# A fused attention and two-layer kernel: a sixth chunk of the gated unit by seven products, and another order of a unit's products

## The diff under test

Chunk 8 moves from the ordinary list to that of seven products. The last two products of a unit (7 and 4) now come right behind product 1 of the next unit, ahead of its products 6 and 5; VectorE takes the sums that belong to them ahead of the next unit's X and Y sums instead of behind them. The order of a unit's stretch on TensorE was 1, 6, 5, (7, 4 of the unit before), 2, 3 and is now 1, (7, 4 of the unit before), 6, 5, 2, 3. The split of chunk 2's weights into high and low, and that of chunk 3's sums, move to earlier places in the lists of ScalarE and GpSimd, and two of the sums of chunk 3's weights move from step 4 to step 0 on VectorE. Since the chunk behind the list SEVEN now has an odd number, its split buffers are chosen by a new function.

```diff
--- before.py
+++ after.py
@@ -80,8 +80,8 @@
 
 
 
-SEVEN = range(3, 8)
-CONV = (0, 1, 2, 8, 9, 10, 11)
+SEVEN = range(3, 9)
+CONV = (0, 1, 2, 9, 10, 11)
 AFTER = SEVEN[-1] + 1
 SEVEN_UNITS = 2 * len(SEVEN)
 
@@ -548,6 +548,10 @@
             return FIRST_F1.index((f, blk)) if f < 2 else NBLK * conv(f) + blk
 
 
+        def split_at(f):
+            return f % 2 if f < SEVEN[0] else (f - AFTER) % 2
+
+
         def seven(u):
             return SEVEN[0] + u // 2, u % 2
 
@@ -895,9 +899,10 @@
                 pool.wait_ge(x_scaled, p + 1)
                 nc.gpsimd.tensor_tensor(x_lo[x_own], own[:], f32(x_hi[x_own]), ALU.subtract).then_inc(x_done, 1)
 
-            def gv_lo_part(f, a):
+            def gv_lo_part(f):
+                a = split_at(f)
                 pool.wait_ge(gv_hi_done, conv(f))
-                nc.gpsimd.tensor_tensor(gv_lo[a][:], gv_raw[a][:], f32(gv_hi[a][:]), ALU.subtract).then_inc(gv_split, 1)
+                nc.gpsimd.tensor_tensor(gv_lo[a][:], gv_raw[f % 2][:], f32(gv_hi[a][:]), ALU.subtract).then_inc(gv_split, 1)
 
             chunk0 = [x[:].rearrange("p a c n -> p (a c) n") for x in (gv_raw0, gv_hi0, gv_lo0)]
 
@@ -950,7 +955,7 @@
             sum_q(1)
             for p in range(NHEAD // 2):
                 pair_of_heads(p)
-            gv_lo_part(1, 1)
+            gv_lo_part(1)
 
 
             def st_lo_part(n, j, nth):
@@ -1031,9 +1036,9 @@
                 ins.then_inc(w2_split, 1)
 
             sw_sums_13(SEVEN[0])
+            gv_lo_part(2)
 
             pool.wait_ge(st_summed, 8)
-            gv_lo_part(2, 0)
             for nth, (n, j) in enumerate(ST_ORDER):
                 if nth == 2:
                     sw_lo_raw(SEVEN[0])
@@ -1053,12 +1058,12 @@
                 if n == 1:
                     sh_lo_part(u - 1)
                 if n == 0 and f + 1 == AFTER:
-                    gv_lo_part(f + 1, (f + 1) % 2)
+                    gv_lo_part(f + 1)
             sh_lo_part(SEVEN_UNITS - 1)
 
             pool.wait_ge(sh_lo_done, SEVEN_UNITS)
             for f in range(AFTER + 1, F1CH):
-                gv_lo_part(f, f % 2)
+                gv_lo_part(f)
             for k in range(DCH + 2):
                 wo_lo_part(k)
             w1_lo_part(0)
@@ -1267,13 +1272,16 @@
                 else:
                     pe.wait_ge(conv_done, conv_step(SEVEN[0] - 1, b) + 1)
 
-            def seven_165(u):
+            def seven_1(u):
+                f, n = seven(u)
+                if n == 0:
+                    pe.wait_ge(sw_split, 3 * sw_count(f) + 1)
+                seven_bank_free(u, 0, value0_done, (sig_done, h32_done)[n])
+                seven_product(u, 0, 0, seven_quarter(u, 0, 0)).then_inc(s1_ready, 1)
+
+            def seven_65(u):
                 f, n = seven(u)
                 conv_done = (sig_done, h32_done)[n]
-                if n == 0:
-                    pe.wait_ge(sw_split, 3 * sw_count(f) + 1)
-                seven_bank_free(u, 0, value0_done, conv_done)
-                seven_product(u, 0, 0, seven_quarter(u, 0, 0)).then_inc(s1_ready, 1)
                 if n == 0:
                     pe.wait_ge(sw_split, 3 * sw_count(f) + 3)
                 if u < 2:
@@ -1313,12 +1321,13 @@
                 f1_step(0, blk, conv_step(2, blk) - NBLK + 1)
 
             for u in range(SEVEN_UNITS):
-                seven_165(u)
+                seven_1(u)
                 if u >= 1:
                     seven_74(u - 1)
+                seven_65(u)
                 seven_23(u)
 
-            a = AFTER % 2
+            a = split_at(AFTER)
             pe.wait_ge(gv_split, conv(AFTER) + 1)
             pe.wait_ge(value0_done, SEVEN_UNITS - 1)
             f1_part(a, 0, 0, None)
@@ -1334,7 +1343,7 @@
             for f in range(AFTER + 1, F1CH):
                 pe.wait_ge(gv_split, conv(f) + 1)
                 for blk in range(NBLK):
-                    f1_step(f % 2, blk, conv_step(f, blk) - NBLK + 1)
+                    f1_step(split_at(f), blk, conv_step(f, blk) - NBLK + 1)
 
 
             for k in range(2 * DCH):
@@ -1611,7 +1620,7 @@
                 act.wait_ge(gv_loaded[f % 2], 32 * (f // 2) + 32)
 
             def gv_hi_part(f):
-                a = f % 2
+                a = split_at(f)
                 gv_there(f)
                 if f == 2:
                     act.wait_ge(v_ready, conv_step(0, NBLK - 1) + 1)
@@ -1622,7 +1631,7 @@
                     act.wait_ge(gated_done, SEVEN_UNITS - 1)
                 elif f > AFTER + 1:
                     act.wait_ge(v_ready, NBLK * conv(f) - NBLK)
-                copy(gv_hi[a][:], gv_raw[a][:]).then_inc(gv_hi_done, 1)
+                copy(gv_hi[a][:], gv_raw[f % 2][:]).then_inc(gv_hi_done, 1)
 
 
             for piece, done in enumerate(k_begin_loaded):
@@ -1700,15 +1709,15 @@
                 copy(h1_hi[n][:, f], gh[n][:]).then_inc(sh_hi_done, 1)
 
             for u, (f, blk) in enumerate(FIRST_STEPS):
-                if u == 4:
+                sigmoid_part(u, blk)
+                if u == 3:
                     gv_hi_part(2)
-                sigmoid_part(u, blk)
                 h1_hi_part(f, u, blk)
                 if u in (2, 4):
                     for n, j in ST_ORDER:
                         if n == u // 4:
                             st_hi_part(n, j)
-                if u == 5:
+                if u == 3:
                     act.wait_ge(x_done, LAST // 2)
                     act.wait_ge(x_tail, NHEAD - LAST)
                     sw_hi_raw(SEVEN[0])
@@ -2076,7 +2085,7 @@
                 dve.wait_ge(sY_done, u + 1)
                 add(half(sg, n, 1), u, 2, half(cv, n, 1), gate1_done)
 
-            def gated(u):
+            def values(u):
                 n = u % 2
                 both = cv[n][:].rearrange("p (k n) -> p k n", k=2)
                 dve.wait_ge(s7_ready, u + 1)
@@ -2086,6 +2095,9 @@
                 dve.wait_ge(s4_ready, u + 1)
                 dve.wait_ge(s7_added, u + 1)
                 add(half(cv, n, 0), u, 0, half(cv, n, 0), value0_done)
+
+            def gated(u):
+                n = u % 2
                 dve.wait_ge(gates_done, u + 1)
                 dve.wait_ge(value0_done, u + 1)
                 if u >= 2:
@@ -2100,11 +2112,13 @@
                     sx_whole(u // 2)
                 if u in (1, 3):
                     st_sums(u // 2)
-                if u == 4:
+                if u == 0:
                     sw_sums_24(SEVEN[0])
 
             for u in range(SEVEN_UNITS):
                 f, n = seven(u)
+                if u >= 1:
+                    values(u - 1)
                 x_and_y(u)
                 if u >= 1:
                     gated(u - 1)
@@ -2113,6 +2127,7 @@
                 gates(u)
                 if n == 0 and f + 1 in SEVEN:
                     sw_sums_24(f + 1)
+            values(SEVEN_UNITS - 1)
             gated(SEVEN_UNITS - 1)
 
             dve.wait_ge(gated_done, SEVEN_UNITS)
```

## The program it belongs to

```python
# q, k, v: (2, 8, 1152, 64)
q_pool = q.reshape(B, H, S // 2, 2, D).mean(axis=3)
scores = scale * np.matmul(q_pool, k.transpose(0, 1, 3, 2))
attn = softmax(scores)                       # row maximum subtracted first
x = matmul(attn, v)                          # 1152 tokens x 512
# gated unit: w_gate, w_val 512 x 1536, w_out 1536 x 512
gate = 1.0 / (1.0 + np.exp(-(x @ w_gate)))
val = x @ w_val
x = gate * val @ w_out
# experts: router 512 x 8, w1 8 x 512 x 1024, w2 8 x 1024 x 512
P = exp(x @ w_router - max), then 8 rounds of row and column normalisation
for e in range(8):
    out += P[:, e:e + 1] * (np.maximum(x @ w1[e], 0.0) @ w2[e])
```

## Baseline

| what | before |
|---|---|
| time, median of 3 | 1251.0 us (1250.13 to 1251.59) |
| the profiled execution | 1249.94 us |
| its span | 1248.1 us |
| TensorE (PE) busy | 1234.6 us, 99% |
| VectorE (DVE) busy | 795.6 us, 64% |
| ScalarE (ACT) busy | 594.4 us, 48% |
| GpSimd (POOL) busy | 620.6 us, 50% |
| granted TensorE clock | 1.00 |

### One profiled run, no edit

The page is one execution under the profiler, slowest core; times in us unless marked ns, Lnnn a source line. Parts: engine busy times, 40 slices in busy tenths (PEclk is TensorE's granted clock), DMA queues, the critical chain, the costliest instruction groups (busy, mean ns, idle before and its releaser), DMA issues.

```text
span 1248.1 us, 19864 instructions
## 1 busy us (share of the span) xinstructions
PE 1234.6 (99%) x7606; PEld 1131.2 (91%) x7606; DVE 795.6 (64%) x1674; ACT 594.4 (48%) x1239; POOL 620.6 (50%) x505
## 2 busy tenths in 40 slices
PE   8999999999999999999999999999999999999999
PEld 7888888898999899998998998998998998998998
DVE  7999999987753134776566466466466466466444
ACT  7999999954343244444353233233233233233221
POOL 6577777827852365654255254254254254255221
DMA  6767777401121331222222122222222122122112
GB/s 171 120 120 119 120 120 119 95 18 34 52 72 31 102 101 52 66 69 69 67 69 68 63 74 69 61 74 69 58 77 69 58 76 70 57 76 71 51 35 93
DMA packets 98911, 95.37 MB, mean 76 GB/s; under 512 B 14528, under 2 KB 73152, under 8 KB 98816
## 3 DMA queue, kind: packets, MB, share of 16 engines
q1 hardware_dynamic: 98496, 93.77, 29.9%
q10 hardware_dynamic: 320, 0.33, 0.1%
HBM read 88.59 MB, written 2.40 MB: 73 GB/s over the span
## 4 chain that ended last, share of the span: by engine, by line
PE 87%; ACT 6%; DVE 4%; issue 2%; POOL 1%; DMA 0%; SPq 0%; DVEq 0%; ACTq 0%; POOLq 0%
PE bank L1242 12%; PE bank L1243 12%; PE bank L1244 12%; PE bank L1492 11%; PE bank L1491 11%; PE bank L1493 10%; PE bank L1127 5%; PE bank L1100 4%; PE bank L1140 3%; PE bank L1141 3%; ACT probs L1600 2%; ACT pT_hi L1519 2%; PE bank L1211 1%; PE bank L1209 1%; PE bank L1210 1%
## 5 line engine op out<-in xcount | busy, mean ns | idle before, releaser
L2177 DVE TENSOR_TENSOR c<-bank,c 128x256 f32<-128x256 f32 (+1 forms) x448 | 197.2, 456 | 281.7 <-PE bank L1244 275.2
L1030 POOL TENSOR_TENSOR w_lo<-w_raw,w_hi 128x512 fp32r<-128x512 f32 x128 | 163.6, 1299 | 288.0 <-ACT w_hi L1519 288.0
L1492 PE MATMUL bank<-w_lo,h_hi 128*128 128x512 f32 x578 | 225.2, 390 | 0.0
L1491 PE MATMUL bank<-w_hi,h_hi 128*128 128x512 f32 x578 | 225.1, 390 | 0.0
L1493 PE MATMUL bank<-w_hi,h_lo 128*128 128x512 f32 x578 | 224.5, 388 | 0.0
L1796 ACT ACTIVATE h_hi<-c 128x256 fp32r<-128x256 f32 (+1 forms) x256 | 112.5, 445 | 160.3 <-DVE c L2177 160.0
L1493 PEld LDWEIGHTS bank<-w_hi,h_lo 128*128 128x128 f32 x578 | 108.6, 188 | 22.9
L1519 ACT ACTIVATE c<-bank 128x256 f32<-128x256 f32 (+1 forms) x64 | 26.2, 410 | 214.8 <-PE bank L1244 214.8
L1491 PEld LDWEIGHTS bank<-w_hi,h_hi 128*128 128x128 f32 x578 | 108.6, 188 | 20.8
L1952 DVE TENSOR_REDUCE part_min<-bank 128x1 f32<-128x256 f32 (+2 forms) x216 | 114.7, 558 | 19.8 <-PE bank L1141 13.2
L1492 PEld LDWEIGHTS bank<-w_lo,h_hi 128*128 128x128 f32 x578 | 108.6, 188 | 20.0
(11 more groups left out here) (206 smaller groups left out, 3122.5 us busy)
## 6 DMA issues: line engine op xcount, KB each, us to landing
w_raw<-in_moe_w SPq DMA_DIRECT2D x64, 512.0 KB, 3.6
w_raw<-in_moe_w SPq DMA_DIRECT2D x64, 256.0 KB, 3.1
q_raw<-in_q SPq DMA_DIRECT2D x30, 288.0 KB, 4.8
k_raw<-in_k SPq DMA_DIRECT2D x30, 288.0 KB, 7.5
wo_raw<-in_moe_w_out SPq DMA_DIRECT2D x16, 384.0 KB, 3.3
v_raw<-in_v SPq DMA_DIRECT2D x16, 288.0 KB
gv_raw<-in_moe_w_gate SPq DMA_DIRECT2D x12, 256.0 KB, 2.9
gv_raw<-in_moe_w_val SPq DMA_DIRECT2D x12, 256.0 KB, 3.3
```

Of the source, the lines that this page charges most:

```text
L1030: ins = nc.gpsimd.tensor_tensor(w2_lo[:, u % 2, c], w2_raw[:, c], f32(w2_hi[:, u % 2, c]), ALU.subtract)
L1491: nc.tensor.matmul(dst, hh, wh, start=(first and c == 0), stop=False)
L1492: nc.tensor.matmul(dst, hh, wl, start=False, stop=False)
L2177: nc.vector.tensor_tensor(dst[:, 0:w], bank[:, (u + b) % 3, 0:w], other[:, 0:w], ALU.add).then_inc(done, 1)
```

## Measured

The kernel needs nearly the same time, 0.41% less.

| | before | after |
|---|---|---|
| time, median of 6 | 1250.57 us (1249.57 to 1251.59) | 1245.4 us (1245.21 to 1246.07) |
| ratio, 95% interval | | 0.9959 [0.9946, 0.9972] |
| span of the profiled execution | 1248.1 us | 1243.5 us |
| first matmul of the gated unit to its last one before the output product | 154.4 us (258.66 to 413.09) | 149.8 us (258.59 to 408.40) |

A forecast was written before the change was run, and what follows sets the result against it. TensorE's back-to-back matmuls set the time, with only its waits and instruction count on the path. Gains 1.6 + 1.5 + 1.0 + 0.4 less 0.4 us make 4.1 us: 1246.9 us, range 1244.6 to 1249.6.

The forecast's parts named there:

- columns that chunk 8 saves by seven products: TensorE, chunk 8: 72 ordinary matmuls over 384 columns, 12.7 us, become 11.1 us by seven products; gain 1.6 us.
- wait for the split weight sums gone: TensorE at a chunk's narrow unit: two products moved ahead give the sums some 1.7 us more; 1.5 us over three chunks goes.
- wait at the first narrow unit shorter: TensorE's 2.15 us wait for the copy of product 1: earlier sums and split take off half, 1 us.
- wait for chunk 2's split gone: TensorE at the third chunk by seven: its own wait for its split goes, giving 0.4 us.
- new wait of product 3 for the Y sum: Product 3 overwrites product 5's bank, with only product 2 between (0.7 us narrow, 0.88 us wide); 0.4 us cost over twelve units.
- the slower case that the forecast named: VectorE, held up by GpSimd, brings each Y sum 0.5 us late: twelve units cost 6 us, 1253 us; slower chance 0.06.

## Afterwards

### Why the prediction was right

The forecast was 1246.9 us, 4.1 us less than 1251.0 us, in a range of 1244.6 to 1249.6 us; measured were 1245.4 us, and 5.2 us less than the kernel before by the medians of six. The stretch of the gated unit up to the output product fell by 4.6 us (154.4 us to 149.8 us), and that is all of the 4.6 us between the two spans. The main cause is that TensorE, whose row of matmuls sets the time there, has 1.6 us of columns less and 3.0 us of waits less. Term by term, by the distances of matmul starts:

| term | forecast | in the traces |
|---|---|---|
| columns that chunk 8 saves by seven products | 1.6 us | 1.6 us |
| wait for the split weight sums gone | 1.5 us | 2.7 us |
| wait at the first narrow unit shorter | 1.0 us | 1.9 us |
| wait for chunk 2's split gone | 0.4 us | 0.7 us |
| new wait of product 3 for the Y sum | -0.4 us | -2.1 us |
| sum | 4.1 us | 4.8 us, rounded terms; the stretch fell by 4.6 us |

- **Chunk 8.** The count of columns was right. Put back to the ordinary way alone, the chunk cost 1.0 us in the stretch, since as a chunk by seven it puts its weight sums ahead of chunk 7's wide unit, which then waits about 0.45 us.
- **The wait for the split sums.** That the two products moved ahead would cover it was right: with the old order alone put back it returned in five chunks. The size was too small. The forecast took the 1.5 us of idle time that the profile names in three chunks. The starts show 0.77 us for each, as idle time is counted only from a matmul's end, and the next matmul is 0.1 us late as well; and a fourth chunk waited 0.35 us that the profile doesn't name as idle.
- **The first narrow unit.** The cause was named rightly, that VectorE's small subtractions are held up beside GpSimd's long ones; taking half of the 2.15 us was too careful. It fell from 2.4 us to 0.5 us because two weight sums of VectorE, which had taken 5.1 us beside GpSimd's low parts, were made in 0.84 us while it was idle, so GpSimd's last long parts ended 2.6 us sooner. With only these sums and their split late the wait was 2.1 us again. With GpSimd's two long parts made in four halves, in the kernel before, it fell to 1.0 us, but the time stayed (ratio 0.9994), since GpSimd's work grew from 6.18 us to 6.63 us and the same hold fell on VectorE's next instructions.
- **Chunk 2.** With its split alone late this wait was 1.4 us and the stretch 1.2 us longer. Against the kernel before the gain is 0.66 us.
- **The Y sum.** This is the term with the largest error. The forecast set the Y sum's 0.49 us and a hand-over against the 0.88 us of product 2 and found that it just fits, with 0.4 us allowed in all. The sum itself does fit: where nothing holds VectorE, the hand-over takes 0.20 us before the sum and 0.05 us behind it, just the 0.25 us of the forecast, and no wide unit waits. But VectorE came to it 0.42 to 0.51 us late in four wide units, because a weight sum ahead of it was held 1.7 us by GpSimd, and each of these units waited 0.38 to 0.47 us, 1.7 us in all; five narrow units, where the sum has 0.7 us, lost 0.08 us each. This was the very mechanism of the slower case that the forecast named, of the size named there (0.5 us), in four units instead of all twelve. Gains reckoned 2.4 us too small on one side (2.7, 1.9 and 0.7 us against 1.5, 1.0 and 0.4 us) and this cost, 1.7 us too small, on the other nearly cancelled, so that the sum came so close is in part luck. With the weight sums moved ahead of the gate sums the waits of the four wide units were gone and the stretch was 148.2 us and 148.3 us in two traces, 1.5 us less than with the change.

What the order itself is worth was settled apart from that. With the sums moved early, the old order of the products still waited 0.35 us in each of five chunks, and its stretch was 149.5 us against 148.3 us. So the new order is worth 1.2 us with the sums early and 1.4 us without.

A part of the gain is not in the two profiles. When the first narrow unit waits 2.1 us or more, TensorE's clock sometimes falls behind it. Of 44 executions of the kernel before in the three sets of experiments, 27 had a mean granted clock under 1.000 (0.997 to 0.999); of the 20 executions of the two kernels with this wait put back, 11 had; of the 64 executions of the others, the changed kernel's among them, none. In two profiles the place is seen: 0.50 of the clock, 1.2 GHz, for some 3.4 us behind the wait, at a price of 1.4 us and 1.6 us of slower matmuls, of which about 0.35 us covers a wait that stands there at full clock. In the profiled execution of the kernel before the clock was 1.00 there, so that the drop belongs to this wait in its other executions too is likely and not shown.

Left open: halving GpSimd's instructions elsewhere and a place for the second chunk's weight sums that doesn't meet GpSimd when the first copy is early weren't tried, and why the narrow units still lose 0.08 us each isn't settled. The best version found is the changed kernel with the weight sums ahead of the gate sums, with ratios of 0.9951 [0.9938, 0.9963] and 0.9943 [0.9929, 0.9957] against 0.9959 and 0.9955 for the changed kernel. The intervals overlap; that it is faster rests on the 1.5 us in the traces.

### What to carry to other kernels

Count a wait of TensorE from the distances of matmul starts and not from the idle time that the profile names: here 0.52 us of named idle time cost 0.77 us, and 0.28 us were not named at all. When a sum must fit between two products, ask first when its engine gets to it, and look in its list for an instruction that a neighbour can hold. In this kernel an instruction of VectorE with both inputs in SBUF cost its own time (0.41 us) where GpSimd was idle and up to GpSimd's whole instruction (2.6 us) where it wasn't, so small preparing work goes where GpSimd is idle, even long before it is needed.

### What the runs showed of the hardware

- VectorE's sums and subtractions with both inputs in SBUF ended some 0.3 to 0.4 us behind the end of the GpSimd instruction beside them, and the profile counts the hold as VectorE's busy time. 128x256 took 0.41 us alone and 2.5 to 2.6 us beside GpSimd instructions of 2.6 us; 128x384 took 0.56 us alone, 2.18 us beside instructions of 3.1 us, and 0.79 us when these were halved. VectorE's sums with one input in PSUM kept 0.42 us (256 columns) and 0.49 us (320) beside GpSimd's low parts.
- A start just behind GpSimd's is enough for a hold. VectorE's weight sum that came at 307.66, 0.03 us behind a GpSimd instruction, took 1.55 us.
- An idle time of TensorE of 2.09 us in one profile and of 1.82 us in another was followed by some 3.4 us at half clock (0.50), with 256-column matmuls at 0.21 us instead of 0.118 us; behind one of 2.15 us, in the kernel before, the clock stayed at 1.00. Behind idle times of up to 1.17 us no profile showed it.
- The first matmul after a wait was followed by the next after 0.22 us (256 columns) or 0.25 us (320), some 0.10 us more than in a row, behind every wait of TensorE of 0.25 us or more at full clock.
